# Attention scores issued two groups ahead, one tile on each side of the turned group

### Which function is being tuned?

```python
def _attn_ref(q, k, v, n_sink, window):          # q, k, v: 2 x 8 x 768 x 64; 4 sinks, window 128
    scores = scale * np.matmul(q, k.transpose(0, 1, 3, 2))
    rel = pos[:, None] - pos[None, :]
    keep = (pos[None, :] < n_sink) | ((rel >= 0) & (rel < window))
    scores = np.where(keep, scores, -1e9)
    scores = scores - np.max(scores, axis=-1, keepdims=True)
    a = np.exp(scores)
    a = a / (np.sum(a, axis=-1, keepdims=True) + 1e-09)
    return np.matmul(a, v)
...
x = _moe_ref(attention, ...)     # 4 experts, the best 2 of each row, causal attention in each
return _moe2_ref(x, ...)         # gelu, layer norm, mixing over rows, gate, x + gated @ w_out
```

### What does the change do?

In the loop, a step now issues the scores of the group two ahead, the first tile before its own turn and the second after it. Masks and exponentials are taken two groups ahead too, so that group 6 is masked and exponentiated before the loop. On VectorE the addition of epsilon to the row sums now comes before the first mask, and the second mask comes after the copy. GpSimd gathers the next pair's sinks ahead of scaling this pair's output.

```diff
@@ GpSimd @@
             for p in range(PAIRS):
-                if p >= 2:
-                    gather_sinks(p)
                 if 1 <= p <= KT:
                     split_x(p - 1)
                 split_strip(p)
-                if p == 0:
-                    gather_sinks(1)
+                if p + 1 < PAIRS:
+                    gather_sinks(p + 1)
                 scale_x(p)
@@ ScalarE @@
             copy_group(3)
+            exp_group(6)
             copy_group(4)
             for i in range(FIRST_STEADY, STEPS):
-                if i + 1 < STEPS:
-                    exp_tile(i + 1, 0)
+                if i + 2 < STEPS:
+                    exp_tile(i + 2, 0)
                 copy_group(i)
-                if i + 1 < STEPS:
-                    exp_tile(i + 1, 1)
+                if i + 2 < STEPS:
+                    exp_tile(i + 2, 1)
@@ VectorE @@
             copy_group(3)
+            mask_group(6)
             take_x(0)
             copy_group(4)
             for i in range(FIRST_STEADY, STEPS):
                 p, g = divmod(i, GROUPS)
                 last = g == GROUPS - 1
-                if i + 1 < STEPS:
-                    mask_tile(i + 1, 0)
                 if last:
                     add_eps(p)
-                if i + 1 < STEPS:
-                    mask_tile(i + 1, 1)
+                if i + 2 < STEPS:
+                    mask_tile(i + 2, 0)
                 if last:
                     invert_sums(p)
                 copy_group(i)
+                if i + 2 < STEPS:
+                    mask_tile(i + 2, 1)
                 if last:
                     copy_sinks(p)
@@ TensorE: score_group(i) is now score_tile(i, 0) and score_tile(i, 1) @@
             for i in range(FIRST_STEADY, STEPS):
-                if i > FIRST_STEADY and i + 1 < STEPS:
-                    score_group(i + 1)
+                if i + 2 < STEPS:
+                    score_tile(i + 2, 0)
                 if i == STEPS - 1:
                     project("k", 0, 0, "masked", 2 * T * PAIRS)
                 turn_group(i)
+                if i + 2 < STEPS:
+                    score_tile(i + 2, 1)
                 weigh_keys(i - 1)
                 if i % GROUPS == GROUPS - 1:
                     turn_sinks(i // GROUPS)
```

More of the change, by code:

```diff
@@ L1237, in wait, with score_tile @@
                     pe.wait_ge(s_[name], n)
-            def score_group(i):
[L1241 to L1253, removed]
+            def score_tile(i, u):
+                p, g = divmod(i, GROUPS)
+                s, t = p % 2, 2 * g + u
+                if t == 0:
+                    pe.wait_ge(qk_in[s], 32 * (p // 2 + 1))
+                wait("masked", 2 * (T * p + t) - 2)
+                c, w = (0, BLK) if t == 0 else ((t - 1) * BLK + SINK, WIN)
+                for h in range(2):
+                    half = slice(h * D, (h + 1) * D)
+                    last = nc.tensor.matmul(banks[:, 2 * u + h, 0:w], qd[s][half, t * P:(t + 1) * P], kd[s][half, c:c + w],
+                                            start=True, stop=True)
+                last.then_inc(s_["scored"], 1)
+            def score_group(i):
+                score_tile(i, 0)
+                score_tile(i, 1)
             def turn_group(i):
```

### What did one profiled run look like?

How to read it: one execution, slowest core, us unless ns; L and a number is a source line. 1 busy time by engine, 2 the same in 40 slices (tenths; PEclk the granted TensorE clock), 3 DMA queues, 4 the chain that set the end, 5 groups by cost and what they waited for, 6 DMA issues and landing times.

```text
span 352.9 us, 6978 instructions
## 1 busy us (share of the span) xinstructions
PE 344.9 (98%) x2592; PEld 290.2 (82%) x2592; DVE 191.6 (54%) x562; ACT 164.7 (47%) x457; POOL 108.6 (31%) x126
## 2 busy tenths in 40 slices
PE   7999988999999999999999999999999999999997
PEld 3677665666798898798989878999988889999886
DVE  3974779777633385755456675994479000354100
ACT  3881676777723565555445566641145114111111
POOL 5540675663323216510001288682013000000000
PEclk9999999999999999999999999999999999999999
DMA  7741646764221200000000043420000210000021
GB/s 275 263 168 51 224 158 215 216 212 129 70 72 38 60 2 2 1 2 3 0 2 2 0 113 98 106 61 0 0 2 0 89 61 30 0 2 0 35 85 61
DMA packets 13808, 25.63 MB, mean 73 GB/s; under 512 B 1648, under 2 KB 6096, under 8 KB 13776
## 3 DMA queue, kind: packets, MB, share of 16 engines
q1 hardware_dynamic: 13776, 25.20, 22.2%
HBM read 22.00 MB, written 3.19 MB: 71 GB/s over the span
## 4 chain that ended last, share of the span: by engine, by line
PE 90%; ACT 3%; DVE 3%; issue 1%; DMA 1%; SPq 0%; DVEq 0%
PE banks L1454 14%; PE banks L1229 13%; PE banks L1230 13%; PE banks L1231 13%; PE banks L1380 6%; PE banks L1352 6%; PE banks L1293 6%; PE banks L1335 6%; PE banks L1265 5%; PE banks L1251 4%; ACT Pa L543 3%; PE banks L1405 2%; PE banks L1301 2%; DMA qd<-in_qT 1%; PE banks L1361 1%
## 5 line engine op out<-in xcount | busy, mean ns | idle before, releaser
L543 ACT ACTIVATE Pa<-Pa,NMa 128x260 f32<-128x260 f32 (+1 forms) x96 | 46.2, 484 | 24.6 <-DVE NMa L830 24.6
L618 ACT ACTIVATE Pb<-Pb,NM 128x128 f32<-128x128 f32 (+5 forms) x48 | 31.7, 661 | 19.0 <-DVE NM L975 19.0
L830 DVE CUSTOM_DVE_ANT_0 Pa<-banks,win 128x260 f32<-128x260 f32 (+1 forms) x96 | 33.7, 401 | 8.8 <-PE banks L1251 8.4
L1086 DVE SCALAR_TENSOR_TENSOR G<-banks,g_col,b_row 128x384 f32<-128x384 f32 x16 | 9.9, 618 | 51.2 <-PE banks L1454 50.5
L975 DVE CUSTOM_DVE_ANT_0 Pb<-banks,causal 128x128 f32<-128x128 f32 (+5 forms) x48 | 27.7, 621 | 14.9 <-PE banks L1335 14.8
L1454 PE MATMUL banks<-w_sgL,vnH 128*128 128x384 f32 x96 | 32.4, 338 | 0.0
L667 ACT ACTIVATE gH<-G 128x384 fp32r<-128x384 f32 x16 | 8.4, 526 | 43.0 <-DVE G L1089 43.0
L1251 PE MATMUL banks<-kd,qd 64*128 64x260 f32 (+1 forms) x192 | 26.4, 392 | 0.5 <-DVE NMa L830 0.3
L1265 PEld LDWEIGHTS banks<-ident,Pa 128*128 128x128 f32 x176 | 18.9, 141 | 8.7 <-issue 4.6
L1265 PE MATMUL banks<-ident,Pa 128*128 128x128 f32 x176 | 24.5, 280 | 0.7 <-ACT PTa L553 0.7
L1293 PE MATMUL banks<-PTa,va 128*64 128x256 f32 (+1 forms) x224 | 23.9, 343 | 0.2
(11 more groups left out here) (169 smaller groups left out, 894.4 us busy)
## 6 DMA issues: line engine op xcount, KB each, us to landing
kd<-in_kT SPq DMA_DIRECT2D x8, 396.0 KB, 4.5
qd<-in_qT SPq DMA_DIRECT2D x8, 384.0 KB, 5.9
va<-in_v SPq DMA_DIRECT2D x8, 384.0 KB, 3.5
R<-inverses SPq DMA_DIRECT2D x16, 192.0 KB, 3.4
out<-O SPq DMA_DIRECT2D x11, 256.0 KB, 2.0
raw<-in_w_sgT SPq DMA_DIRECT2D x9, 256.0 KB, 2.7
w_in_raw<-in_w_in SPq DMA_DIRECT2D x2, 1024.0 KB, 9.3
raw<-in_w_b SPq DMA_DIRECT2D x8, 193.0 KB, 3.3
```

The costliest lines, as they stand in the source:

```text
L543: nc.scalar.activation(Pa[s][:, h, t, a:WIN], Pa[s][:, h, t, a:WIN], ACT.Exp, bias=NMa[:, s, h, t:t + 1], scale=-1.0, accum_out=RSa[:, s, ...
L618: nc.scalar.activation(Pb[e][t][:, :], Pb[e][t][:, :], ACT.Exp, bias=NM[:, e, t:t + 1], scale=-1.0, accum_out=RS[:, 2 * duo + e, t:t + 1]) ...
L830: nc.vector.tensor_tensor_reduce(out=Pa[s][:, h, t, a:WIN], in0=banks[:, 2 * u + h, 0:WIN - a], in1=m[:, :], scale=-SCALE, scalar=3.0e38, ...
```

### What were the times without the change?

| | before |
|---|---|
| time, median of 3 runs | 353.72 us (352.93 to 354.73) |
| profiled execution, its own time | 354.88 us |
| its span | 352.9 us |
| PE busy | 344.9 us (98%) |
| DVE / ACT / POOL busy | 191.6 / 164.7 / 108.6 us |
| granted TensorE clock | 1.0 of full speed |

### Faster or slower?

The edit hardly moved the run time (+0.48%).

The changed kernel took 355.59 us, median of 20 runs (355.11 to 357.55), against 353.85 us for the kernel before in 20 runs (352.84 to 355.87). The ratio is 1.0048, with an interval of 1.0034 to 1.0061: about 1.7 us slower, where 353.7 us and no change had been predicted.

What follows compares the result with a forecast made beforehand. The prediction took TensorE to bound the attention stage. Its sum was 353.7 + 3.1 (split) - 2.35 (two waits) - 0.8 (exponentials) = 353.7 us, no change that matters, range 351.6 to 356.4 us.

Steps and rivals of the forecast that it cites:

- What bounds the stage: Attention stage, up to about 98 us: TensorE bounds it, its only clear idle being waits of 1.10 and 1.25 us.
- The cost of the split: Loop's 17 score-issuing steps: four changes of matmul kind instead of three, 0.18 us each, 3.1 us more.
- The gain from the two waits: TensorE's waits before the sinks' transpose: both go, 1.10 + 1.25 = 2.35 us less.
- How the waits arise: VectorE's addition took 1.60 us beside GpSimd's multiplication, delaying masks and reciprocal; earlier gather gains nothing, since VectorE arrived last.
- That a stall would be absorbed by the step: VectorE's addition, at the head of its step, has a step of about 3 us to absorb a stall.
- The gain from the exponentials: Once a pair the turn waits for an exponential, 1.14 against 1.02 us; gone six or seven times, 0.8 us.
- within 0.5%: Whole kernel: time within 0.5% of the kernel before, chance 0.58.
- The strongest way to a slower kernel: Changes of kind around scores cost 0.3 us, not 0.18, and one stall stays: 356.8 us; slower by over 0.5%: 0.23.

### Why was the prediction wrong?

**The cause of the outcome.** The change is slower because it splits the scores. With two groups of look-ahead but the two score tiles issued together the kernel took 352.98 us, and with the split 355.59 us. By two traces in which TensorE had no large wait the split costs 79.68 - 76.29 = 3.39 us between the first transpose of the sinks and the experts' first scores, 0.20 us in each of 17 steps; two tiles take 2 x 0.64 us, one group 1.08 us. The medians are 2.6 us apart; a second trace of the unsplit kernel had a wait of 0.60 us that the changed kernel's two traces don't have. What the change gains, about 1.2 us, is smaller than that.

**What bounds the stage** was said rightly: TensorE, with two waits before the transpose of the sinks as its only large idle time. After the change it has none between 40 and 90 us.

**The cost of the split** was predicted from how long the transposes of six and of eight blocks last: 0.18 us for each extra change between kinds of matmul, 17 times, 3.1 us. That was the right place and slightly small: 3.4 us. Scores use half the rows of the array (64*128 in the rows), transposes all of it (128*128), the weighting half the columns (128*64). Within a group the second tile waits on a semaphore of its own too, and the group still takes 1.08 us, so it is not such a wait that costs 0.20 us. The Trainium skill, "TensorEngine Tiling (Array Packing)", Key Properties, says that changing the tiling mode drains TensorE. The measured 0.20 us per extra change agrees with such a cost, though no run here shows the drain itself, and none interrupts a group with another of its own kind.

**The gain from the two waits** was the step that failed: "I expect both waits to go: 1.10 + 1.25 = 2.35 us". Both went, but the typical execution of the kernel before doesn't have 2.35 us of them. The traced execution took 354.88 us, 1.0 us above the median of its kernel, and a second trace at 354.44 us had 1.80 us. Moving GpSimd's gather ahead of its multiplication, and nothing else, removed the waits and took the median from 353.66 to 352.74 us: 0.9 us (0.5 to 1.4 us by the interval of the ratio). The prediction subtracted the waits of a slow draw from the median of all draws. That the profiled execution stood above all three runs then known was in the table from the start.

**How the waits arise** was half seen. The prediction named VectorE's addition, stalled beside GpSimd's multiplication, and said that the earlier gather "takes nothing more off the path, since VectorE, not GpSimd, arrived last". That was wrong in two ways. With VectorE's addition left out, TensorE waited 2.13 us for the gather, which stood behind the multiplication, and that behind a DMA. And the place of the gather decides when the multiplication can start: put first, the gather holds the multiplication back until the pair's exponentials are there, so that the addition, which waits for the same exponentials, is through before it. With that order alone, addition and gather start together at 45.9 us, the multiplication at 46.6 us, and no wait is left. With two groups of look-ahead the exponentials and the gather come earlier, and the multiplication can meet the addition again, as at 64.67 and 64.88 us with unsplit scores. For the stall, the Trainium skill, "SBUF — State Buffer", Who interferes with whom, says that a VectorE instruction in a two-port mode and a GpSimd instruction take one pair of ports in turn, for the whole instruction. The traces agree: the addition of 0.17 us lasted 1.60 us when it started 0.25 us after a multiplication of 1.82 us, and ended with it.

**That a stall would be absorbed by the step** held for the order as changed: stalled additions of 0.93 and 1.08 us in its trace gave no wait. Look-ahead alone does not ensure it. With the scores unsplit and both masks between the addition and the reciprocal, an addition of 1.63 us gave a wait of 0.60 us. There the reciprocal ended only about 0.5 us before the transpose even where nothing was stalled; in the changed kernel it ended 0.97 us before it in spite of an addition of 1.08 us, so by an estimate from these rows 1.63 us would have fitted too.

**The gain from the exponentials**, 0.8 us for six or seven shorter turns, was too large. The turn does fall from 1.14 to 1.02 us, and a pair from 9.89 us with GpSimd's order alone to 9.78 us with the unsplit look-ahead. But the trace with GpSimd's order alone has only five such turns, 0.6 us, and part is given back. In the last pair no scores are left to cover VectorE's copy of the output, 0.97 us, and with the unsplit look-ahead the weighting behind it came about 0.1 us late and took 0.65 us instead of 0.58 us. From the first transpose of the sinks to the experts' scores the unsplit look-ahead took 76.29 us and GpSimd's order alone 76.59 us, both without a large wait: 0.3 us.

**The sum by the runs**: + 3.4 for the split, - 0.9 for the waits, - 0.3 for the exponentials, 2.2 us. Measured were 1.7 us (1.2 to 2.2 us by the interval of the ratio). The 0.5 us between them is no more than the interval of the 0.9 us alone, and where it belongs stays open. The range, 351.6 to 356.4 us, held the time, and so did "within 0.5%", by a hair: 355.59 us lies 0.48% above the time before. But the step was slower and clear of noise, where no change had been forecast. All three terms erred in favour of the change, by 1.45 us for the waits, 0.5 us for the exponentials and 0.3 us for the split. The strongest way to a slower kernel, 356.8 us, which lay outside the range itself, was named in kind, but neither of its sizes was right: a change of kind costs 0.2 us and not 0.3 us, and no stall stayed on the path in the traces.

### What carries over to other kernels?

Where TensorE is always busy, issuing the same groups of matmuls further ahead cost nothing here, and interleaving them did: each extra change between kinds of matmul cost 0.2 us, so keep matmuls of one kind together. Nor did the distance buy much: with GpSimd's order alone the kernel took 352.74 us, with the order and two groups of look-ahead, unsplit, 352.98 us. When an idle wait is to be won back, compare the profiled execution's own time with the median first; a wait that differs between executions is worth its typical length, not the one in the trace. And when two engines feed one wait, look at the second to arrive as well: an in-order queue that holds a DMA wait ahead of urgent work is cured by putting the urgent work first, which alone gave 352.74 us here.

### What did the runs show of the hardware?

- In three traces four weight loads around 7 us took 0.50 or 0.51 us (the changed kernel twice, the one with two groups of look-ahead and unsplit scores once) and in the others 0.30 to 0.34 us, while the profile gave a granted clock of 1.00 for those windows. Where that pace lasted until about 9.5 us the stage began at 31.0 or 31.8 us, elsewhere at 29.8 to 30.2 us. The programs don't differ there.
- Shortly before the end of one wait of 2.1 us the granted clock fell from its upper level (2.4 GHz, 1.00) to its lower one (1.2 GHz; 0.52 on average from 52 to 56 us) and was back at 1.00 some 7 us later; that execution took 357.65 us. The waits of up to 1.25 us in the attention stage of the other traces had no such fall.
- The reciprocal of 128x12 kept its 0.22 us in every trace, also where it ran beside GpSimd's multiplication of 1.82 us (at 46.63 us with GpSimd's order alone), while the addition on as many elements grew from 0.17 to as much as 1.75 us.
